# Second layer's h·sigmoid(1.702h) as one ScalarE activation out of PSUM, in a fused softmax-window and two-layer kernel on one core

**Profiler page.** How to read it: one execution, slowest core, us unless ns; L and a number is a source line. 1 busy time by engine, 2 the same in 40 slices (tenths; PEclk the granted TensorE clock), 3 DMA queues, 4 the chain that set the end, 5 groups by cost and what they waited for, 6 DMA issues and landing times.

```text
span 1222.0 us, 25527 instructions
## 1 busy us (share of the span) xinstructions
PE 1156.3 (95%) x10252; PEld 992.2 (81%) x10252; DVE 845.3 (69%) x723; ACT 632.8 (52%) x648; POOL 479.1 (39%) x249
## 2 busy tenths in 40 slices
PE   1789999999999999999999999999999999999997
PEld 1578797887878879787887978788797887979985
DVE  5888768586675867668586675867667586765553
ACT  1376454645545464554545545464554546445553
POOL 6866408072360905327081450806236090530000
PEclk9789999999999999999999999999999999999999
DMA  6230000000000000000000000000000000000000
GB/s 191 69 120 1 33 14 25 8 13 32 13 32 13 0 32 13 32 13 32 0 13 32 13 32 13 17 15 13 32 13 32 13 0 32 13 0 14 1 11 16
DMA packets 17412, 30.89 MB, mean 25 GB/s; under 512 B 1650, under 2 KB 14066, under 8 KB 17264
## 3 DMA queue, kind: packets, MB, share of 16 engines
q1 hardware_dynamic: 17392, 30.60, 8.6%
HBM read 24.30 MB, written 6.29 MB: 25 GB/s over the span
## 4 chain that ended last, share of the span: by engine, by line
PE 69%; DVE 12%; issue 12%; ACT 5%; POOL 1%; DMA 0%; DVEq 0%; ACTq 0%; SPq 0%
PE hidden L714 29%; PE acc L733 14%; PE acc L725 14%; PE acc L729 7%; DVE gate L571 6%; ACT g_hi L458 4%; PE hidden L718 4%; DVE g_hi L567 3%; DVE g_lo L574 2%; PE hidden L797 1%; POOL attn L313 1%; ACT first L449 1%; POOL term L290 0%; DVE tail L272 0%; PE hidden L831 0%
## 5 line engine op out<-in xcount | busy, mean ns | idle before, releaser
L714 PE MATMUL hidden<-xin,win 64*128 64x512 f32 x4064 | 677.5, 390 | 16.4 <-DVE gate L571 15.2
L725 PE MATMUL acc<-g_hi,wout 64*128 64x512 f32 x2032 | 557.7, 391 | 14.1 <-DVE g_lo L574 6.3
L714 PEld LDWEIGHTS hidden<-xin,win 64*128 64x128 f32 x4064 | 497.0, 185 | 76.0 <-DVE gate L571 17.3
L574 DVE TENSOR_TENSOR g_lo<-gate,g_hi 128x1024 fp32r<-128x1024 f32 x256 | 429.2, 1677 | 148.7 <-ACT g_hi L458 144.3
L449 ACT ACTIVATE first<-hidden 128x1024 f32<-128x1024 f32 x256 | 263.0, 1027 | 320.1 <-PE hidden L714 314.2
L725 PEld LDWEIGHTS acc<-g_hi,wout 64*128 64x128 f32 x2032 | 370.5, 185 | 59.4 <-DVE g_lo L574 27.1
L733 PE MATMUL acc<-g_lo,wout 64*128 64x512 f32 x1016 | 319.0, 394 | 0.0
L729 PE MATMUL acc<-g_lo,wout 64*128 64x512 f32 x1016 | 314.6, 389 | 0.0
L733 PE MATMUL acc<-g_hi,wout 64*128 64x512 f32 x1016 | 313.0, 388 | 0.0
L567 DVE CAST g_hi<-gate 128x1024 fp32r<-128x1024 f32 x128 | 149.2, 1166 | 150.4 <-ACT gate L454 150.4
L290 POOL TENSOR_TENSOR attn<-window,probs 128x768 f32<-128x768 f32 (+1 forms) x16 | 24.3, 1519 | 575.2 <-DVE probs L554 569.1
(11 more groups left out here) (68 smaller groups left out, 366.6 us busy)
## 6 DMA issues: line engine op xcount, KB each, us to landing
window<-x SPq DMA_DIRECT2D x14, 960.0 KB, 4.8
out<-work SPq DMA_DIRECT2D x64, 96.0 KB, 2.3
work<-moe_w_out SPq DMA_DIRECT2D x8, 384.0 KB, 3.3
work<-moe_w_in SPq DMA_DIRECT2D x4, 512.0 KB, 6.6
work<-moe_w_in SPq DMA_DIRECT2D x8, 256.0 KB, 4.1
probs<-weight_gen SPq DMA_DIRECT2D x1, 1568.0 KB, 15.6
window<-x SPq DMA_DIRECT2D x2, 384.0 KB, 12.5
window<-x SPq DMA_DIRECT2D x2, 283.5 KB
```

The costliest lines, as they stand in the source:

```text
L574: nc.vector.tensor_tensor(g_lo[:, s.k, :], gate[:, s.k, :], g_hi[:, s.k, :], ALU.subtract).then_inc(g_ready, 1)
L714: return nc.tensor.matmul(hidden[:, s.slot, chunk, :], w[rows, wi, odd if chunk else even], xt[rows, xi, :], start=start, stop=stop)
L725: return nc.tensor.matmul(acc[b.acc][:, 0, :], wo[rows, 2 * b.j + c, wcols], g_hi[rows, b.k, c * N:(c + 1) * N], start=start, stop=False)
```

**Old kernel.**

- median of 3 runs: 1225.15 us (1224.44 to 1225.5)
- the profiled execution's own time: 1223.83 us
- its span, first to last instruction: 1222.0 us
- TensorE matmuls, busy: 1156.3 us (95%)
- VectorE, busy: 845.3 us (69%)
- ScalarE, busy: 632.8 us (52%)
- GpSimd, busy: 479.1 us (39%)
- mean granted TensorE clock: 0.991

**Task.**

```
w = softmax(weight_gen, axis=-1)                      # [B, S, 8, 7]
x = sum over k of w[..., k] * x_padded[:, s + k]      # per head of 24 columns
h = x @ w_in1;   g = max(h, 0)**2;               x = g @ w_out1
h = x @ w_in2;   g = h / (1 + exp(-1.702 * h));  out = g @ w_out2
```

**Patch.** The second layer's nonlinearity becomes one ScalarE activation, `Gelu_apprx_sigmoid`, from the PSUM slot into `gate`; the multiply on VectorE is gone, and `first` serves the first layer alone. The activation waits for `g_ready` of two pairs before, which the multiply waited for until now. `first_done` and `gate_done` become `hidden_taken` (the slot has been read, either layer) and `squared` (first layer). `hi_done`, which both engines count up in turn, becomes one semaphore per layer, and its waits count pairs within the layer (`in_layer`). ScalarE's small activation ahead of the rounds is of the new function.

```diff
+        def in_layer(s):
+            return s.g * PAIRS + s.j + 1
...
             def do_pair(s, opened):
                 older = not opened or s.n >= 2
                 act.wait_ge(slot_ready, s.use + 1)
-                if older:
-                    act.wait_ge(gate_done, s.n - 1)
-                func, scale = (ACT.Relu, 1.0) if s.layer == RELU2 else (ACT.Sigmoid, 1.702)
-                nc.scalar.activation(first[:, s.k, :], hidden_of(s), func, scale=scale).then_inc(first_done, 1)
                 if s.layer == RELU2:
-                    act.wait_ge(first_done, s.n + 1)
+                    nc.scalar.activation(first[:, s.k, :], hidden_of(s), ACT.Relu).then_inc(hidden_taken, 1)
+                    act.wait_ge(hidden_taken, s.n + 1)
                     if older:
                         act.wait_ge(g_ready, s.n - 1)
-                    nc.scalar.activation(gate[:, s.k, :], first[:, s.k, :], ACT.Square).then_inc(gate_done, 1)
+                    nc.scalar.activation(gate[:, s.k, :], first[:, s.k, :], ACT.Square).then_inc(squared, 1)
                 else:
-                    act.wait_ge(gate_done, s.n + 1)
+                    act.wait_ge(g_ready, s.n - 1)
+                    nc.scalar.activation(gate[:, s.k, :], hidden_of(s),
+                                         ACT.Gelu_apprx_sigmoid).then_inc(hidden_taken, 1)
+                    act.wait_ge(hidden_taken, s.n + 1)
                     act.wait_ge(g_used, s.n - 1)
-                    nc.scalar.activation(g_hi[:, s.k, :], gate[:, s.k, :], ACT.Copy).then_inc(hi_done, 1)
+                    nc.scalar.activation(g_hi[:, s.k, :], gate[:, s.k, :], ACT.Copy).then_inc(hi_done[GELU], 1)
...
-            nc.scalar.activation(warm[:, :], ident[:, 0:1], ACT.Sigmoid).then_inc(warmed, 1)
+            nc.scalar.activation(warm[:, :], ident[:, 0:1], ACT.Gelu_apprx_sigmoid).then_inc(warmed, 1)
...
                 if s.layer == RELU2:
-                    dve.wait_ge(gate_done, s.n + 1)
+                    dve.wait_ge(squared, in_layer(s))
                     if older:
                         dve.wait_ge(g_used, s.n - 1)
-                    nc.vector.tensor_copy(g_hi[:, s.k, :], gate[:, s.k, :]).then_inc(hi_done, 1)
-                else:
-                    dve.wait_ge(first_done, s.n + 1)
-                    dve.wait_ge(g_ready, s.n - 1)
-                    nc.vector.tensor_tensor(gate[:, s.k, :], hidden_of(s), first[:, s.k, :],
-                                            ALU.mult).then_inc(gate_done, 1)
-                dve.wait_ge(hi_done, s.n + 1)
+                    nc.vector.tensor_copy(g_hi[:, s.k, :], gate[:, s.k, :]).then_inc(hi_done[RELU2], 1)
+                dve.wait_ge(hi_done[s.layer], in_layer(s))
...
-                if b.what == "pair" and b.layer == RELU2:
-                    pe.wait_ge(first_done, b.n + 1)
-                elif b.what == "pair":
-                    pe.wait_ge(gate_done, b.n + 1)
+                if b.what == "pair":
+                    pe.wait_ge(hidden_taken, b.n + 1)
...
-                pe.wait_ge(hi_done, b.n + 1)
+                pe.wait_ge(hi_done[b.layer], in_layer(b))
```

More of the change, by code:

```diff
@@ L193, in build @@
         slot_ready = sem("slot_ready")
-        first_done = sem("first_done")
-        gate_done = sem("gate_done")
-        hi_done = sem("hi_done")
+        hidden_taken = sem("hidden_taken")
+        squared = sem("squared")
+        hi_done = [sem(f"hi_done{l}") for l in (RELU2, GELU)]
         g_ready = sem("g_ready")
@@ L833, in _ @@
             run(opening(), [], opened=True)
-            pe.wait_ge(first_done, FIRST_N - 1)
+            pe.wait_ge(hidden_taken, FIRST_N - 1)
             def behind_round(i):
```

**Forecast.** TensorE, busy 1156.3 of 1222.0 us, was taken as the bound. Gains of 3.4 + 1.1 + 1.25 = 5.8 us off 1223.83 gave 1218.1, or 1219.4 against the median; range 1209 to 1222.9 (0.80).

**Effect.** The kernel needs nearly the same time, 0.42% less.

The changed kernel takes 1220.04 us (median of 6 runs, 1218.95 to 1222.92) against 1225.45 us before (6 runs, 1224.44 to 1226.6): ratio 0.9958, 95% interval 0.9945 to 0.9971. That is 5.4 us less; 5.8 were forecast. The profiled execution took 1219.6 us, its span 1217.8.

What follows compares the result with a forecast made beforehand.

Steps and rivals of the forecast that it cites:

- Bound and place: TensorE bounds; its waits for the multiply, 14 in rounds at xT and in the closing part, are a prize of about 20 us.
- Part 1: PSUM slot of n+7 at xT: free at 428.94, before the turns end; gain would be 17 to 19 us over 14 rounds.
- Part 2: GpSimd before xT: earlier g_lo's delay its end to 429.5 from 428.17, leaving 0.24 us a round, 3.4 us.
- Part 3: Closing part, without GpSimd work: idle before the last but one output's turn and the last g_lo wait shrink, 2.3 us.
- (a): Rival at xT: the wait goes whole, GpSimd ending by 428.4; 21 us less, 1204; chance 0.12.
- (b): Rival at xT: GpSimd held up by one g_lo less; up to 1.2 us a round, 1206 to 1215; chance 0.10.
- (c): Rival at xT: GpSimd ends 0.24 us later still; only the closing part's 2.3 us left, 1222.8; chance 0.11.
- (d): Rival: one more g_lo ahead of GpSimd's last addition each round; 9.5 us slower, 1234.7; with other slower ways 0.05.
- (e): Rival on ScalarE: the new activation needs its table loaded between first-layer and second-layer work; given nothing of its own.
- The sequencer's 8 to 11 us: TensorE's register instruction per pair for the new count: costed at nothing; 8 to 11 us if the sequencer's cover went.

Runs made afterwards that it cites:

- hold: Changed kernel with one wait more: in the rounds, VectorE's g_lo of pairs n+4, n+5 and n+6 waits until TensorE has filled the next slot; 1206.39 us.
- act_copy_hold: Changed kernel with the first layer's copy to g_hi on ScalarE and the three g_lo's held back until the next slot is filled; 1188.67 us.
- old_closing: Changed kernel with the closing part's second-layer pairs as before the change (Sigmoid, VectorE's multiply, copy); 1222.8 us.
- hold_first_two: Changed kernel with g_lo of n+4 and n+5 held back until the next slot is filled, that of n+6 left early; 1215.04 us.
- hold_third: Changed kernel with g_lo of pair n+6 alone held back until the next slot is filled; 1208.18 us.
- counts_alone: Kernel before with g_hi counted per layer (two hi_done semaphores and in_layer) and nothing else changed; 1225.28 us, ratio 1.0004.
- early_start: Changed kernel with VectorE's normalizing of probabilities for the next round's group moved to just behind xT of the round before; 1232.66 us.

**Why the prediction was right.**

**Bound and place.** The prize of this change was TensorE's waits for the multiply, at xT and in the closing part. The changed kernel together with hold shows its size: the rounds go from 1017.8 to 1001.4 us and the closing part gives 2.3, 18.7 us of the 20 or so that were forecast as the whole. It was not all that TensorE's waits could give: the steps of n+3 to n+5, which the prediction calls untouched by the change, were worth another 15.0 us in the rounds of act_copy_hold (1001.4 to 986.5).

**Part 1, the slot.** The activation takes 1.027 us, the lower bound taken. The slot is free in time for plain turns: in hold the step over xT is 4.94 with no idle. The 0.11 us for slower first matmuls after a stop is not borne out: from the hidden product to its tail it is 1.03 us behind the stop and 1.01 without one. The step still falls by 1.32 us (6.26 to 4.94), since the product follows the first turn after 0.48 us there and not 0.58.

**Part 2, GpSimd.** This is the step on which all rests. Forecast was 429.49 for GpSimd's end, measured 429.58. The instructions took 2.82, 2.62, 1.84, 1.61 and 1.83 us, against 2.83, 2.61, 1.84, some 1.65 and 1.84 by the times given there. GpSimd's first instruction of the round had started 0.16 us later than before (398.40 for 398.24). Against the round's beginning its end was forecast at 35.53 and came at 35.55. The hold runs show the mechanism and its order, not only its sum.

The gain per round was mis-sized in two places that nearly cancel, and that part of the agreement is luck. The step over xT won 0.38 us and not 0.24: the turns came 0.06 us behind GpSimd and not 0.11, the product 0.55 us behind the first turn and not 0.58, and its tail 1.01 us behind it and not 1.03. But the three steps behind it are 4.37, 4.35 and 4.37 where they were 4.31 to 4.33. In hold, without any stop, they are 4.34, 4.33 and 4.37, and behind oT, where TensorE stopped in neither kernel, two steps are 4.33 to 4.37 in both; so these 0.1 us go with turns that are followed by no stop. Why is open. A round was forecast at 72.4 us and took 72.41; the 14 rounds together won 2.9 us (1017.8 to 1014.9), where 3.4 was forecast.

**Part 3, closing.** Between the two profiles the closing rounds' 16 steps went from 70.8 to 69.6 us, the rest behind them from 31.2 to 30.1: 2.3 us, as forecast; old_closing brings both back.

**The sum.** Rounds and closing part give 2.9 + 2.3 = 5.2 us between the profiles, and the medians differ by 5.4. The two profiled executions differ by 4.2 only, as the opening took 1.0 us more in the changed kernel's. It spreads by several us between kernels in which the change touches nothing there (first round at 102.2, 103.2, 104.7, 105.1 and 105.9 us in before, changed, hold_first_two, hold and hold_third), so it isn't put down to the change, though no run was made to part it. The granted clock does not explain it: from 20 to 60 us it was 0.83 before and 0.91 in the changed kernel's profile, the shorter opening at the lower clock.

**The rivals.** (a), the wait going whole, is what hold makes of it: 1206.4, for 1204. Its 21 us were 2.6 too many, mostly since the steps behind turns without a stop take back some of what the step over xT gives. (b) did not come of itself; hold_third and hold_first_two, 1208.2 and 1215.0, make two cases of it. (c) and (d) did not come. Nor did (e): there are two table loads in the whole trace, before and after, at 0.9 us and ahead of the first gelu at 105.1 (104.0 before). The sequencer's 8 to 11 us are excluded by counts_alone.

**What to carry to other kernels.**

When an instruction is taken off an engine, look at what its neighbours in the queue then do sooner, and with whom they take turns: here g_lo, with two inputs in SBUF, against GpSimd. The copy to g_hi, with one input in SBUF, takes part in it too (0.70 us alone, 2.03 at 412.23 beside GpSimd in the kernel before); the multiply, with one input in PSUM, did not. If the slower partner feeds the bound, hold the faster one back: a wait can be worth more than the work removed (here 13.6 us against 5.4). And before work is moved to another stretch, add up everything that the engine it shares with has queued there, every consumer of a slot included.

**What the runs showed of the hardware that was not expected.**

That VectorE and GpSimd take turns by whole instructions was read from the trace before; that the end of its last six instructions can be summed up to 0.1 us that way was not expected. The stop of 1.75 us in early_start is followed in some rounds by the clock's lower level, 1.2 GHz, and in others not, at the same idle time (granted 0.84 and 1.00 over 11 us).
